# Folds, first products and last stores of a Fourier stage moved into the drain of attention

**Profile.** How to read it: one execution, slowest core, us unless ns; L and a number is a source line. 1 busy time by engine, 2 the same in 40 slices (tenths; PEclk the granted TensorE clock), 3 DMA queues, 4 the chain that set the end, 5 groups by cost and what they waited for, 6 DMA issues and landing times.

```text
span 967.3 us, 48214 instructions
## 1 busy us (share of the span) xinstructions
PE 929.4 (96%) x21324; PEld 892.2 (92%) x21324; DVE 496.7 (51%) x930; ACT 348.4 (36%) x756; POOL 300.9 (31%) x354
## 2 busy tenths in 40 slices
PE   6899999999999968999999999999999999999998
PEld 4798888898888868999999999999999999999998
DVE  4476767676767649763344433337733223322322
ACT  3466655566655624431222211132322112212210
POOL 6466565656565533964000000029400000000000
PEclk9999999999999989999999999999999999999999
DMA  5368566678666432223000000002000000000000
GB/s 167 112 187 280 189 193 200 205 217 269 205 215 202 144 107 72 83 63 101 1 0 0 0 0 0 0 0 83 14 1 22 21 0 27 14 20 14 7 20 20
DMA packets 47936, 84.01 MB, mean 87 GB/s; under 512 B 5936, under 2 KB 27440, under 8 KB 47888
## 3 DMA queue, kind: packets, MB, share of 16 engines
q1 hardware_dynamic: 46272, 79.28, 25.9%
q0 software_dynamic: 880, 3.69, 1.2%
q10 hardware_dynamic: 736, 0.48, 0.2%
HBM read 67.69 MB, written 7.86 MB: 78 GB/s over the span
## 4 chain that ended last, share of the span: by engine, by line
PE 87%; issue 3%; DVE 3%; POOL 2%; ACT 1%; SPq 1%; DMA 1%; DVEq 0%; POOLq 0%; ACTq 0%
PE d_bank L1490 14%; PE d_bank L1504 13%; PE pp L481 11%; PE c_bank L1504 11%; PE c_bank L1490 11%; PE pr L481 9%; PE ps L481 4%; POOL at L260 2%; PE t_bank L1639 2%; PE t_bank L1626 2%; PE f_bank L1218 2%; PE ps L677 1%; PE ps L537 1%; PE c_pre L1474 1%; PE d_pre L1474 1%
## 5 line engine op out<-in xcount | busy, mean ns | idle before, releaser
L1406 ACT ACTIVATE d_h_hi<-d_bank 128x384 fp32r<-128x384 f32 x96 | 47.1, 491 | 197.3 <-PE d_bank L1490 197.3
L1443 DVE SCALAR_TENSOR_TENSOR d_h_lo<-d_bank,d_h_hi 128x384 fp32r<-128x384 f32 x96 | 53.4, 557 | 72.1 <-ACT d_h_hi L1406 72.1
L1406 ACT ACTIVATE c_h_hi<-c_bank 128x384 fp32r<-128x384 f32 x80 | 37.4, 489 | 143.9 <-PE c_bank L1490 143.9
L1504 PE MATMUL d_bank<-w_lo,d_h_hi 128*128 128x320 f32 x288 | 89.0, 309 | 0.0
L1504 PE MATMUL d_bank<-w_hi,d_h_lo 128*128 128x320 f32 x288 | 89.0, 309 | 0.0
L1504 PE MATMUL d_bank<-w_hi,d_h_hi 128*128 128x320 f32 x288 | 89.0, 309 | 0.0
L1504 PE MATMUL c_bank<-w_hi,c_h_hi 128*128 128x320 f32 x240 | 74.8, 312 | 0.0
L1504 PE MATMUL c_bank<-w_hi,c_h_lo 128*128 128x320 f32 x240 | 74.2, 309 | 0.0
L1504 PE MATMUL c_bank<-w_lo,c_h_hi 128*128 128x320 f32 x240 | 74.1, 309 | 0.0
L1455 DVE TENSOR_TENSOR d_o<-d_bank,u_all 128x320 f32<-128x320 f32 x24 | 11.8, 492 | 111.0 <-PE d_bank L1504 111.0
L1528 POOL TENSOR_TENSOR t_x_lo<-u_all,t_x_hi 128x320 fp32r<-128x320 f32 x6 | 5.1, 881 | 190.1 <-ACT t_x_hi L1523 190.1
(11 more groups left out here) (259 smaller groups left out, 2740.5 us busy)
## 6 DMA issues: line engine op xcount, KB each, us to landing
e_raw<-in_e SPq DMA_DIRECT2D x72, 256.0 KB, 4.3
r_raw<-in_c SPq DMA_DIRECT2D x24, 768.0 KB, 4.3
tok<-tok_of SPq DMA_DIRECT2D x24, 320.0 KB, 2.7
e_raw<-in_e SPq DMA_DIRECT2D x24, 260.5 KB, 4.0
va<-in_c SPq DMA_DIRECT2D x24, 160.0 KB, 2.5
vb<-in_c SPq DMA_DIRECT2D x23, 160.0 KB, 2.7
attention_out<-yout SPq DMA_DIRECT2D x92, 40.0 KB, 1.9
stage<-in_moe_w_ch POOLq DMA_DIRECT2D x4, 640.0 KB, 4.5
```

What stands on the lines that cost most here:

```text
L1406: nc.scalar.activation(h_hi[:, m, :], bank[m % 4][:, 0:TW], ACT.Relu).then_inc(h_hi_done, 1)
L1443: nc.vector.scalar_tensor_tensor(h_lo[:, m, :], bank[m % 4][:, 0:TW], 0.0, h_hi[:, m, :].bitcast(F32), ALU.max, ALU.subtract).then_inc(h_l ...
L1504: last = nc.tensor.matmul(bank[4 + t % 2][:, 0:E], lhs, rhs, start=(m == 0 and i == 0), stop=(m == NM - 1 and i == 2))
```

**Old kernel.**

- time, median of three runs: 968.36 us
- profiled execution: 969.15 us, span 967.3 us
- granted TensorE clock, mean of the span: 0.991 of full speed
- TensorE (PE) busy: 929.4 us, 96% of the span
- VectorE (DVE) busy: 496.7 us, 51%
- ScalarE (ACT) busy: 348.4 us, 36%
- GpSimd (POOL) busy: 300.9 us, 31%
- drain of attention on TensorE: 339.92 to 359.4 us of the span
- first products of the Fourier stage begin: 359.44 us

**Computes.**

```python
# r, k, v, w, a, b: (4, 8, 768, 40); state: 40 x 40 for each batch and head
for t in range(768):                                   # linear attention with a state
    y[t]  = r[t] @ state
    Sa    = state @ a[t]
    state = state * w[t] - outer(Sa, b[t]) + outer(v[t], k[t])
x = heads side by side                                 # (4, 768, 320)
u = x + real(fft(fft(x, axis=tokens), axis=channels))  # Fourier stage
un = (u - mean(u)) / sqrt(var(u) + 1e-6)
x = u + relu(un @ w_ch1) @ w_ch2                       # MLP c
u = x + token mix of x (two matmuls over the tokens, relu between)
out = u + relu(u @ w_ch1') @ w_ch2'                    # MLP d
```

**Patch.**

`first` and its banks move from the Fourier stage into the class `FourierOperands`, and the banks are shared with attention (`pr`, `singles`). On VectorE the token and channel folds of batch 0's first piece go after `n8` of the last group, their rests after `xt` of the group before, where that group's `y` now stands too; the folds of the last piece and the token fold of batch 1 go after `ru`. ScalarE splits the first piece and stores after `res3`. TensorE does the first products of piece 0 after `ut` and `ru` of the last group, and waits for the split tables ahead of the drain. The copy of tok is issued ahead of the store. In the Fourier stage two adds of each round go ahead of the second channel fold, and the norm's statistics and scale go among the adds of the last round.

```diff
-ORDER_SP = [("store", -5), ("cp", -4), ("vb", -4), ("va", -2), ("e", 0), ("rr", -3)]
+ORDER_SP = [("cp", -4), ("store", -5), ("vb", -4), ("va", -2), ("e", 0), ("rr", -3)]
...
     # scalar, attention
                 nc.scalar.copy(by_pair(res_b), in_r(0)).then_inc(ready[name], 1)
+                if name == "res3" and n == NG - 1:
+                    for eo in (0, 1):
+                        early.head(act, 0, eo)
+                    act.wait_ge(done["y"], NG - 1)
+                    store(act, NG - 2, 1)
...
         windows(ORDER_ACT, run, empty)
-        act.wait_ge(done["y"], NG - 1)
-        store(act, NG - 2, 1)
-        for eo in (0, 1):
-            early.head(act, 0, eo)
         early.head(act, 1, 0)
...
     # vector, attention
-                if name == "ru" and n == NG - 1:
-                    early.tokens_folded(dve, 0)
-                    for eo in (0, 1):
-                        early.channels_folded(dve, 0, eo)
-                    for eo in (0, 1):
-                        early.rest(dve, 0, eo)
...
+            if name == "y" and n != NG - 2:
+                result(n)
+            if name == "n8" and n == NG - 1:
+                early.tokens_folded(dve, 0)
+                for eo in (0, 1):
+                    early.channels_folded(dve, 0, eo)
+            if name == "xt" and n == NG - 2:
+                result(n)
+                for eo in (0, 1):
+                    early.rest(dve, 0, eo)
+            if name == "ru" and n == NG - 1:
+                early.tokens_folded(dve, 1)
+                for eo in (0, 1):
+                    early.channels_folded(dve, 1, eo)
+                early.tokens_folded(dve, 2)
 
         windows(ORDER_DVE, run, empty)
-        early.tokens_folded(dve, 1)
-        for eo in (0, 1):
-            early.channels_folded(dve, 1, eo)
...
     # tensor, attention
+        pe.wait_ge(early.tok_lo_done, early.HT)
         for g in range(NG + 1, NG - min(a for _, a in ORDER_PE)):
             for name, ahead in ORDER_PE:
                 if g + ahead < (NG - 1 if name in STATE_ONLY else NG):
                     unit(name, g + ahead)
+                if g + ahead == NG - 1 and name in ("ut", "ru"):
+                    early.first(pe, 0, ("ut", "ru").index(name))
...
     # scalar, Fourier stage
+                if b == B - 1:
+                    norm.root(act, 0)
                 turned(b)
-            norm.root(act, 0)
...
     # vector, Fourier stage
-            early.tokens_folded(dve, piece(1))
...
                     if b < B - 1:
+                        if eo:
+                            for n in range(BESIDE):      # BESIDE = 2
+                                add(b - 1, n)
                         early.channels_folded(dve, piece(b + 1), eo)
-                for n in range(NU):
+                for n in range(BESIDE if b < B - 1 else 0, NU):
                     add(b - 1, n)
-                    if b < B - 1 and n % 2:
-                        if n < 4:
-                            early.rest(dve, piece(b + 1), n // 2)
-            dve.wait_ge(added, NU)
-            norm.statistics(dve, 0, rows)
-            norm.scale(dve, 0, 0, rows)
+                    if b < B - 1 and n in (2, 3):
+                        early.rest(dve, piece(b + 1), n - 2)
+                    if b == B - 1 and n == 0:
+                        dve.wait_ge(added, NU)
+                        norm.statistics(dve, 0, rows)
+                    if b == B - 1 and n == 3:
+                        norm.scale(dve, 0, 0, rows)
...
     # tensor, Fourier stage
-            pe.wait_ge(early.tok_lo_done, HT)
-            first(0, 0, HT - 1)
-            first(0, HT - 1, HT)
-            first(1, 0, HT)
+            first(0)                                     # the last piece of batch 0
+            first(1)
```

More of the change, by code:

```diff
@@ L102, in attention @@
     spare = [sb(f"spare{i}", [1, 32]) for i in range(3)]
-    pr = ctx.enter_context(nc.psum_tensor("pr", [P, 2, 512], F32))
+    pr, singles = early.pr, early.singles
     pairs = [ctx.enter_context(nc.psum_tensor(f"pp{i}", [P, 2, 512], F32)) for i in range(2)]
-    singles = [ctx.enter_context(nc.psum_tensor(f"ps{i}", [P, 512], F32)) for i in range(2)]
     bank = {name: (pairs if pair else singles)[i] for name, (pair, i) in BANKS.items()}
@@ L377, in empty, with result @@
             nc.vector.memset(spare[1][0:1, k:k + 1], 0.0).then_inc(ready[name], 1)
+        def result(n):
+            passed(dve, "y_b", n + 1)
+            dve.wait_ge(done["tokd"], n + 1)
+            if n >= 2:
+                dve.wait_ge(stored[n % 2], NSTORE * (n // 2))
+            nc.vector.tensor_tensor(yout[n % 2][:, :, :, :], pair_heads("y_s"), by_pair(tokd[n % NTOK]), ALU.mult).then_inc(done["y"], 1)
         def run(name, n):
@@ L926, with __init__ @@
 class FourierOperands:
-    def __init__(self, nc, sb, sem, given, fold_hi):
+    def __init__(self, nc, sb, sem, given, fold_hi, pr, singles):
+        self.pr, self.singles = pr, singles
         HT = S // 2 // P
@@ L939, in __init__ @@
         self.fold_hi_done, self.fold_lo_done = sem("f_fold_hi_done"), sem("f_fold_lo_done")
+        self.filled_first = sem("f_filled_first")
         self.pieces = [(0, 0, HT - 1), (0, HT - 1, HT)] + [(b, 0, HT) for b in range(1, B)]
@@ L989, in rest, with pair_bank, last_bank, columns @@
                                      ALU.subtract).then_inc(self.fold_lo_done, 1)
+    def pair_bank(self, eo):
+        return (self.singles[0][:, :] if eo else self.pr[:, 0, :]).rearrange("p (c n) -> p c n", c=2)
+    def last_bank(self, eo):
+        return self.singles[1][:, :] if eo else self.pr[:, 1, :]
+    def columns(self, eo):
+        n = (SE, SO)[eo]
+        return n, eo * 2 * SE, slice(eo, eo + 2 * n - 1, 2)
+    def first(self, pe, i, eo, spent=None):
+        _, t0, t1 = self.pieces[i]
+        n, c0, _ = self.columns(eo)
+        ab, last_bank = self.pair_bank(eo), self.last_bank(eo)
+        parts = [[(ab[:, 0, 0:n], CHANNELS["a"], slice(c0, c0 + n)), (ab[:, 1, 0:n], CHANNELS["b"], slice(c0 + n, c0 + 2 * n))],
+                 [(last_bank[0:KR, 0:2 * n], CHANNELS["c"], slice(c0, c0 + 2 * n))]]
+        for unit, groups in enumerate(parts):
+            if spent:
+                pe.wait_ge(*spent(eo, unit))
+            if unit == 0:
+                pe.wait_ge(self.fold_hi_done, self.count(i, eo))
+            for k, (out, ch, c) in enumerate(groups):
+                for t in range(t0, t1):
+                    self.nc.tensor.matmul(out, self.fold_hi[:, eo, t, ch], self.tok_hi[:, t, c], start=(t == 0 and k == 0), stop=False, skip_group_check=True)
+                    self.nc.tensor.matmul(out, self.fold_hi[:, eo, t, ch], self.tok_lo[:, t, c], start=False, stop=False, skip_group_check=True)
+            if unit == 0:
+                pe.wait_ge(self.fold_lo_done, self.count(i, eo))
+            for out, ch, c in groups:
+                for t in range(t0, t1):
+                    last = self.nc.tensor.matmul(out, self.fold_lo[:, eo, t, ch], self.tok_hi[:, t, c], start=False, stop=(t == self.HT - 1), skip_group_check=True)
+            if t1 == self.HT:
+                last.then_inc(self.filled_first, 1)
 class Spectrum:
@@ L1014, in fourier @@
         HT = HS // P
-        tok_hi, tok_lo, fold_hi, fold_lo = early.tok_hi, early.tok_lo, early.fold_hi, early.fold_lo
-        fold_hi_done, fold_lo_done = early.fold_hi_done, early.fold_lo_done
         m_hi, m_lo = sb("m_hi", [P, 2, E1], F32R), sb("m_lo", [P, 2, E1], F32R)
@@ L1021, in fourier @@
         prefetch = Prefetch(nc, sem, given.stage, w_jobs)
-        bank = [ctx.enter_context(nc.psum_tensor(f"f_bank{i}", [P, 512], F32)) for i in range(8)]
-        FIRST_BANKS, SECOND_BANKS, START_BANKS = (0, 1, 6, 7), (2, 3, 4, 5), (0, 1, 6)
+        bank = [ctx.enter_context(nc.psum_tensor(f"f_bank{i}", [P, 512], F32)) for i in range(4)]
+        start_bank = (early.pr[:, 0, :], early.pr[:, 1, :], early.singles[0][:, :])
         tab_hi, tab_lo = sem("tab_hi"), sem("tab_lo")
-        filled_first, filled = sem("filled_first"), sem("filled")
+        filled_first, filled = early.filled_first, sem("filled")
         hi_done, lo_done, back_done = sem("hi_done"), sem("lo_done"), sem("back_done")
@@ L1031, in fourier @@
         NU = len(UNITS)
[L1033 to L1041, removed]
+        BESIDE = 2
+        columns = early.columns
+        pair_bank, last_bank = early.pair_bank, early.last_bank
         def first_count(b, eo, last):
@@ L1052, in unit_bank @@
         def unit_bank(b, n):
-            return bank[SECOND_BANKS[(NU * b + n) % 4]]
+            return bank[(NU * b + n) % 4]
         @block.sync
@@ L1111, in _ @@
                         fold_head(b + 1, eo)
+                if b == B - 1:
+                    norm.root(act, 0)
                 turned(b)
-            norm.root(act, 0)
             for f in range(3):
-                start.head(act, f, bank[START_BANKS[f]])
+                start.head(act, f, start_bank[f])
```

(17 more changed lines are left out.)

**Effect.** The kernel needs nearly the same time, 0.33% more.

The kernel became slower. It takes 972.21 us, median of 20 runs, beside 968.75 us for the kernel before in its own 20 runs; the ratio is 1.0033, with a 95% interval of 1.0022 to 1.0044. One of the 20 runs of the kernel before took 3721.79 us; the median does not hang on it.

A forecast was written before the change was run, and what follows sets the result against it. TensorE was taken to bound this stretch, except in attention's drain and at two Fourier-stage stalls. The terms +3 - 4 - 1 made about -2 us, giving 966.0 us, range 961.0 to 971.5 us.

The forecast's parts named there:

- the new wait: Ahead of attention's drain: TensorE waits for GpSimd's split tables, costing 5.5 us, about 6 with folds beside the split on VectorE.
- the stretch up to the second batch's first product: From attention's drain on: by the sum of its terms, the second batch's first product starts about 3 us later.
- round one: Fourier stage: two adds amid the folds remove most of a 2.02 us wait and a slow-clock stretch, some 4 us together.
- the norm's statistics and scale done earlier: End of the Fourier stage's adds: doing them earlier saves about 1 us before the turn.
- swallow the stall of 3.70 us: At 351.11 us in the drain: the new wait probably absorbs this stall, whose releaser the profile doesn't show.
- strongest way to the other side: Drain: the 3.70 us stall returns and the clock stays low; net +3 to +4 us, about 972 us; slower given 0.25.
- The lower clock after the idle time: Drain: TensorE runs at a lower granted clock after the longer idle, about 2 us more for its short matmuls.
- The low parts of the folds: VectorE does both rests before u of the last group, holding its transpose back by about 2 us.
- its wait of 1.30 us: Ahead of y_k: the copy of tok no longer stands behind the store, which removes this wait.
- fill gaps: Between the last attention steps: first products fill the gaps, some 5 us of them.

**Why the prediction was wrong.**

The main cause of the slower kernel is the new wait on TensorE for the split tables, put ahead of the drain of attention. It lasts 8.25 us, where that place waited 0.79 us before. Added alone to the kernel before, with 6.32 us of wait, it costs 6.8 us (975.34 for 968.56); moved back to just ahead of the first product, with everything else of the change left in, it gives back 4.3 us (967.91 for 972.21). The drain's first matmul does not need the tables, but all of the drain stands behind the wait.

The prediction was -2 us, 966.0 us with a range of 961.0 to 971.5; measured were 972.21 us, 3.5 us slower by the medians. It put +3 us on the stretch up to the second batch's first product, -4 us on round one (the second product of batch 0 and the adds and folds beside it), and -1 us on the norm's statistics and scale done earlier. Point by point:

- That the wait exists and that GpSimd's split ends it was right. Its size, taken as 5.5 to 6 us, was 7.5 us over the old 0.79 us: the folds beside the split stretched it from 7.7 us (to 345.40) to 9.6 us (to 347.56), more than was allowed for. This error alone does not decide it. With the folds moved to after the split the wait was 1.9 us shorter and the kernel still took 972.91 us.
- The step that failed is that the new wait would swallow the stall of 3.70 us ahead of the last correction, a stall for which the profile names no releaser. It came back with 3.70 us after the change and with 3.71 us in the kernel with the wait alone. The idle time ahead of the drain was added to the stall; it didn't replace it. The prediction named this as its strongest way to the other side, with 972 us, and gave slower by over 0.2% a chance of 0.25; that way is the one that came, though the clock did not stay low through the drain, as that way also had it.
- The traces suggest why a wait at that place did not cover the stall; no run tests it. A packet of an instruction queue (q8, 16 KB) lies in the stall: it starts at 348.52 us in the kernel before, 8.6 us after the drain's first matmul, and at 357.03 us after the change, 9.4 us after it. So it moved along with the drain.
- The lower clock after the idle time was right in kind: 0.50 at the start of the drain. About 2 us were put down for it; the last correction shows 0.8 us beyond the later start, since the clock was up again before the stall (0.91 on average from 351.0 to 359.4 us).
- The low parts of the folds, computed on VectorE ahead of u of the last group, were to hold its transpose back by about 2 us. They cost nothing: the transpose comes 1.25 us after the last correction's first matmul, before the change (351.11, 352.36) and after it (359.65, 360.90), since VectorE did this work from 356.80 on, in the stall.
- The copy of tok was to save its wait of 1.30 us, and first products were to fill gaps, "some 5 us of them". From the last correction to the second batch's first product 2.4 us came back, for both together. So the gaps gave about 1 us, and with the wait out of the way the work moved into the drain gave as little: the second product then begins 37.30 or 37.84 us after the last transposes of attention's loop, for 38.64 before.
- The second batch's first product was to start about 3 us later; it started 6.1 us later (375.81 for 369.70). The terms that the prediction lists up to there (+6 for the wait, -3.7, +2, +2, -1.3) make +5, so its +3 counts the filled gaps as some 2 us, which it doesn't say. The swallowing that failed, 3.7 us, is the largest error; the longer wait and the smaller gain of the gaps add to it, the smaller cost of the clock and of VectorE's work take 3.2 us off.
- Round one was to give back some 4 us: 6.10 us of delay were 3.17 at the first products of batch 2, so 2.9 us came. In the kernel before with nothing but two adds put ahead of the second channel fold 3.0 us came there too, of which 1.8 us were lost again, 1.5 us of them at waits for VectorE; by the medians the adds are worth 1.0 us (967.61 for 968.56).
- Statistics and scale done earlier were to save about 1 us. They saved nothing: the wait of 0.88 us for the scale, ahead of the transposes for MLP c, is gone, but the scale now stands ahead of four adds on VectorE, and TensorE waits 1.02 us for one of them. The scale itself takes 2.73 us there, where it took 1.16 us; GpSimd was busy for 8.54 of the 9 us from 416 to 425 us, for 3.44 before. Whether that is what slowed it was not tested.

Left open: whether the instruction packet is what the 3.70 us stall waits for, and whether the folds' place is worth anything once the wait is moved (967.03 us with the folds moved too, 967.91 us without, overlapping intervals).

**What to carry to other kernels.**

A wait on TensorE held everything behind it here, also matmuls that did not need what it waited for: put a wait directly ahead of the first instruction that needs it, and check in the trace when that will be done, by adding what the same change puts beside it. An idle time without a named releaser must not be counted as slack that a new wait may fill; here it came back in full. Look in the DMA packets of that stretch for instruction queues before calling it free. And a wait that is removed gives only what the next wait in line allows: putting two adds earlier took away 3.0 us in round one, and 1.8 us were lost again behind it, most of it at waits for VectorE.

**What was not expected of the hardware.**

The stall ahead of the last correction depends on where the idle time before it lies. With TensorE idle for 8.25 or 6.32 us ahead of the drain it was 3.70 and 3.71 us; with 3.98 us of idle time in the middle of the drain it was 0.96 us. The Trainium skill, "Runtime: NRT & Kernel Launch", section "Instruction fetch mechanics", says that an engine's sequencer fetches its instructions in blocks while it runs, and that a branch out of the fetched part forces a fetch first. The traces fit a fetch: queue q8, of kind instruction, moves packets of 16,384 bytes, and one of them ends 1.5 to 1.7 us ahead of the last correction in every kernel, whatever the length of the stall (us):

| kernel | stall | packet | last correction begins | from the packet's end |
|---|---|---|---|---|
| before | 3.70 | 348.52 to 349.41 | 351.11 | 1.70 |
| after the change | 3.70 | 357.03 to 357.94 | 359.65 | 1.71 |
| before, with the wait added | 3.71 | 355.69 to 356.58 | 358.11 | 1.53 |
| after, wait moved to the first product | 0.96 | 351.17 to 352.32 | 353.78 | 1.46 |
| after, wait moved and folds after the split | 3.86 | 349.14 to 350.03 | 351.56 | 1.53 |
| after, folds after the split, wait kept | 4.07 | 354.42 to 355.31 | 356.88 | 1.57 |
| before, with the two adds earlier | 3.44 | 348.00 to 348.89 | 350.38 | 1.49 |

Only with the wait moved and the folds left beside the split does the packet come while TensorE still has matmuls to do, and only there is the stall short. The profile doesn't name the engine that the queue serves, and no run changes the fetch alone; that it is TensorE's, and that the stall waits for it, is argued and not shown. Whether a branch plays a part, no run here shows.

Folds of 0.49 us took 2.10 us beside GpSimd's split, and the three casts of the split went from 2.37 to 3.56 us, the three subtractions from 5.39 to 6.08 us: the larger part of the loss fell on VectorE.
